# A fused attention and mixture-of-experts kernel: the routing's small VectorE operations cut and regrouped

**Profiler page.** The page is one execution under the profiler, slowest core; times in us unless marked ns, Lnnn a source line. Parts: engine busy times, 40 slices in busy tenths (PEclk is TensorE's granted clock), DMA queues, the critical chain, the costliest instruction groups (busy, mean ns, idle before and its releaser), DMA issues.

```text
span 852.8 us, 15404 instructions
## 1 busy us (share of the span) xinstructions
PE 838.9 (98%) x4868; PEld 744.4 (87%) x4869; DVE 499.0 (59%) x995; ACT 422.2 (50%) x776; POOL 402.5 (47%) x293
## 2 busy tenths in 40 slices
PE   7999999999999999999999999999999999999998
PEld 6899999999999888888887888888888888999997
DVE  7788877888877887322232222222276776676664
ACT  3777777777777763212111211111145665564554
POOL 8554445555877104648959959577532030000000
PEclk9999999999999999999999999999999999999999
DMA  5112211142232015987645545363444020000101
GB/s 146 53 43 62 64 42 42 42 142 67 92 130 102 1 56 181 310 298 241 237 151 172 197 148 184 118 214 115 155 133 152 1 75 27 12 1 0 38 1 38
DMA packets 51521, 91.28 MB, mean 107 GB/s; under 512 B 9376, under 2 KB 18592, under 8 KB 50976
## 3 DMA queue, kind: packets, MB, share of 16 engines
q1 hardware_dynamic: 40832, 67.26, 23.5%
q0 software_dynamic: 3360, 11.01, 4.4%
q10 hardware_dynamic: 7296, 12.59, 4.4%
HBM read 73.78 MB, written 17.06 MB: 107 GB/s over the span
## 4 chain that ended last, share of the span: by engine, by line
PE 89%; DVE 5%; ACT 2%; issue 2%; POOL 2%; DMA 0%; DVEq 0%; POOLq 0%; ACTq 0%
PE ps L1640 10%; PE ps L1642 10%; PE ps L1641 10%; PE ps L1460 5%; PE ps L1490 5%; PE ps L1506 4%; PE ps L1508 4%; PE ps L1507 4%; PE ps L1491 4%; PE ps L1766 4%; PE ps L1767 4%; PE ps L1765 4%; PE ps L1752 3%; PE ps L1750 3%; PE ps L1751 3%; PE ps L1679 2%
## 5 line engine op out<-in xcount | busy, mean ns | idle before, releaser
L639 POOL TENSOR_TENSOR W<-stage,W 128x2048 fp32r<-128x2048 f32 x32 | 147.3, 4602 | 2.6
L1023 DVE TENSOR_REDUCE mx<-ps 128x1 f32<-128x384 f32 x225 | 119.6, 551 | 17.8 <-PE ps L1460 17.8
L1035 DVE TENSOR_TENSOR pl__80<-ps,ph 128x576 fp32r<-128x576 f32 x144 | 108.0, 750 | 33.5 <-ACT ps L793 33.4
L788 ACT ACTIVATE ph<-ps 128x576 fp32r<-128x576 f32 x144 | 93.9, 652 | 53.5 <-PE ps L1491 52.4
L793 ACT ACTIVATE ps<-ps 128x576 f32<-128x576 f32 x144 | 93.5, 649 | 0.0
L1506 PE MATMUL ps<-ph,vs 128*65 128x288 f32 x288 | 86.1, 299 | 0.4 <-ACT ot L747 0.4
L862 ACT CAST hh<-ps 128x512 fp32r<-128x512 f32 x50 | 26.9, 590 | 119.2 <-PE ps L1679 115.2
L1490 PE MATMUL ps<-qat,kt 128*128 128x288 f32 x288 | 83.8, 306 | 1.3 <-ACT qbt L740 0.6
L1508 PE MATMUL ps<-ph,vs 128*65 128x288 f32 x288 | 84.8, 294 | 0.0
L1507 PE MATMUL ps<-pl__80,vs 128*65 128x288 f32 x288 | 84.6, 294 | 0.0
L1640 PE MATMUL ps<-W,xh 128*128 (+1 forms) x200 | 80.4, 402 | 1.3 <-POOL W L639 0.7
(11 more groups left out here) (220 smaller groups left out, 1960.8 us busy)
## 6 DMA issues: line engine op xcount, KB each, us to landing
stage<-in_moe_w_dram SPq DMA_DIRECT2D x32, 1024.0 KB
y_slots<-ys ACTq DMA_DIRECT2D x25, 256.0 KB
x_slots<-ring SPq DMA_DIRECT2D x22, 256.0 KB
xs<-x_slots ACTq DMA_DIRECT2D x22, 256.0 KB
kn<-in_k_dram SPq DMA_DIRECT2D x16, 288.0 KB, 3.3
vn<-in_v_dram SPq DMA_DIRECT2D x16, 288.0 KB, 2.8
stage<-in_moe_w_in_dram SPq DMA_DIRECT2D x4, 1024.0 KB
stage<-in_moe_w_out_dram SPq DMA_DIRECT2D x4, 1024.0 KB
```

What stands on the lines that cost most here:

```text
L639: pl.tensor_tensor(W[:, slot, 1, part], stage[:, j % 2, :], W[:, slot, 0, part].bitcast(F32), ALU.subtract).then_inc(w_ready, 1)
L1023: ve.tensor_reduce(mx3[:, i:i + 1], ps[:, bank_of(hh, ("m", i)), 0:PIECE], AX_X, ALU.max).then_inc(m_ev, 1)
L1035: ve.tensor_tensor(pl_[:, j % 3, :].rearrange("p (a n) -> p a n", a=2), ps[:, 2 * s_par(hh, j):2 * s_par(hh, j) + 2, 0:HQ], ph[:, j % 3, : ...
```

**Old kernel.**

- time, median of 3 runs: 856.22 us (854.05 to 857.81)
- profiled execution, own time: 854.54 us
- its span: 852.8 us
- TensorE busy: 838.9 us, 98%
- VectorE busy: 499.0 us, 59%
- ScalarE busy: 422.2 us, 50%
- GpSimd busy: 402.5 us, 47%
- chain that ended last: PE 89%, DVE 5%, ACT 2%, issue 2%, POOL 2%

**Computes.**

```python
q_pool = q.reshape(B, H, S // 2, 2, D).mean(axis=3)          # B, H, S, D = 2, 8, 1152, 64
scores = q_pool @ k.T / sqrt(D); attn = exp(scores - max); attn /= attn.sum() + 1e-9
x = (attn @ v) -> rows of 8 heads, 1152 x 512
noisy = x @ w_gate + log1p(exp(x @ w_noise)) * noise         # 8 experts
top2 = the two largest of noisy; weights = softmax of the two (sum + 1e-9)
y = sum over the two experts e: weight * relu(x @ w1[e]) @ w2[e]    # 512 -> 1024 -> 512
h = y @ w_in; out = (h * cos(h)) @ w_out                     # 512 -> 2048 -> 512
```

**Change tried.**

- `o_out` has no operation of its own for the 1e-9 of the denominator: ScalarE adds it, as a bias by row, when it moves the turned output's source (`o_move`). The last head's source is moved and turned in two parts.
- The last head's shares are added to a sum of the heads before it in one addition, and its rows are divided later (`o_rows`), behind the scan.
- The noise product is split, so that two operations instead of three stand behind the logarithm. The indices are compared as they are, without a cast to float; their tail is filled beforehand. The gap of the best two is taken later.
- The first batch's selection is built inside the last cycle, its row operations are spread over the stage, and TensorE makes two of the first tile's products ahead of the last turn.
- The places of batch 1 are computed before the counts of tiles; the table's base is read out of one array with a leading zero. Two `warm` calls are left out and one is halved. ScalarE takes its `away` operations of batch 0 and one of two weight copies in another place.

The diff, without the declarations of names and buffers:

```diff
@@ -744,8 +743,16 @@
                 g = 2 * p + hh
                 act.wait_ge(av_done, KC * (g + 1))
                 at_least(act, ot_done, g)
-                sc.copy(ot[0:D + 1, 0:SQ].rearrange("p (a n) -> p a n", a=2), ps[0:D + 1, 4:6, 0:HQ]
-                        ).then_inc(ot_ev, 1)
+                sc.activation(ot[0:D + 1, 0:SQ].rearrange("p (a n) -> p a n", a=2), ps[0:D + 1, 4:6, 0:HQ],
+                              ACT.Identity, bias=epsc[0:D + 1, 0:1]).then_inc(ot_ev, 1)
+
+            def last_o_move():
+
+                act.wait_ge(av_done, KC * NHEAD)
+                act.wait_ge(ot_done, NHEAD - 1)
+                for a in range(2):
+                    sc.activation(ot[0:D + 1, a * HQ:(a + 1) * HQ], ps[0:D + 1, 4 + a, 0:HQ], ACT.Identity,
+                                  bias=epsc[0:D + 1, 0:1]).then_inc((half_ev, ot_ev)[a], 1)
 
             def soft_noise(b):
 
@@ -811,16 +818,19 @@
                 cycle(p, 2, True, True, True)
             cycle(NHEAD // 2 - 1, 1, True, True, True, False)
             cycle(NHEAD // 2 - 1, 2, True, False, True, False)
-            o_move(NHEAD // 2 - 1, 1)
-
-
-            def rows_of(b):
+            last_o_move()
+
+
+            def away_of(b):
 
                 act.wait_ge(place_done, b + 1)
                 for c in range(QC):
                     i = b * QC + c
                     sc.activation(away[:, i, :], iota_p[:, :], ACT.Abs, scale=-1.0, bias=place_f[:, 0, 1, i:i + 1]
                                   ).then_inc(away_done, 1)
+
+            def rows_of(b):
+
                 for c in range(QC):
                     i = b * QC + c
                     act.wait_ge(away_done, b * QC + c + 1)
@@ -833,14 +843,15 @@
                 act.wait_ge(stage_in[j % 2], 16 * (j // 2 + 3))
                 sc.copy(W[:, 1, 0, j * WPIECE:(j + 1) * WPIECE], stage[:, j % 2, :]).then_inc(wh_done, 1)
 
+            away_of(0)
             soft_noise(1)
             rows_of(0)
+            act.wait_ge(ot_done, NHEAD)
+            act.wait_ge(wh_done, WPIECES)
+            high_w(0)
             act.wait_ge(gap_done, 2)
             sc.activation(e2[:, :], gap[:, :], ACT.Exp).then_inc(e2_done, 1)
-            act.wait_ge(ot_done, NHEAD)
-            act.wait_ge(wh_done, WPIECES)
-            for j in range(2):
-                high_w(j)
+            away_of(1)
             rows_of(1)
 
 
@@ -908,6 +919,7 @@
                     move_x(t + 2, more, stored)
 
             move_x(0)
+            high_w(1)
             relu_a(0)
             move_x(1)
             tile_steps(0, first=True, more=0, stored=1)
@@ -991,7 +1003,7 @@
             low_pad = qb[:, :, :, D:P].rearrange("p a c d -> p (a c) d")
             rest = [(vs[:, :, :, 0, D:D + 1].rearrange("p a c d -> p (a c) d").bitcast(F32), 1.0),
                     (vs[:, :, :, 1, D:D + 1].rearrange("p a c d -> p (a c) d").bitcast(F32), 0.0),
-                    (ot[:, :], 0.0), (turner[D:D + 1, :, D + 1:TURN], 0.0), (nz[:, :, :], 0.0), (ones[:, :], 1.0),
+                    (ot[:, :], 1.0), (epsc[0:D, :], 0.0), (epsc[D:D + 1, :], 1e-9), (turner[D:D + 1, :, D + 1:TURN], 0.0), (nz[:, :, :], 0.0), (ones[:, :], 1.0),
                     (halfpi[:, :], pi / 2), (roundc[:, :], ROUND), (keep[:, :, 1:RT], 1.0), (keep[:, :, 0:1], 0.0)]
             assert len(first) == FIRST_FILLS and len(first + rest) == FILLS - 3
             for dst, value in first:
@@ -1042,24 +1054,24 @@
                 g = 2 * p + hh
                 dve.wait_ge(ot_done, g + 1)
                 at_least(dve, rinv_done, g)
+                at_least(dve, o_norm, g)
                 turned = ps[:, bank_of(hh, ("o", 0)), 0:QC * TURN].rearrange("p (c d) -> p c d", c=QC)
-                ve.tensor_scalar(den_o[:, :], turned[:, :, D], 1e-9, None, ALU.add).then_inc(den_done, 1)
-                at_least(dve, o_norm, g)
-                dve.wait_ge(den_done, g + 1)
-                ve.reciprocal(rinv[:, :], den_o[:, :]).then_inc(rinv_done, 1)
+                ve.reciprocal(rinv[:, :], turned[:, :, D]).then_inc(rinv_done, 1)
                 dve.wait_ge(rinv_done, g + 1)
-                o_rows = x[:, :, bass.ds(g * D, D)]
-                by_head = rinv[:, :].unsqueeze(2).to_broadcast([P, QC, D])
+                by_share = rinv[:, :].unsqueeze(2).to_broadcast([P, QC, 2 * E])
                 share = shares[:, bass.ds(g, 1), :, :].rearrange("p o c e -> p (o c) e")
-                by_share = rinv[:, :].unsqueeze(2).to_broadcast([P, QC, 2 * E])
                 if last:
                     then(ve.tensor_tensor(share, turned[:, :, D + 1:TURN], by_share, ALU.mult))
-                    ve.tensor_reduce(lg[:, QC:RT, :], shares[:, NHEAD - 2:NHEAD + 1, :, :].rearrange("p h c e -> p c e h"),
-                                     AX_X, ALU.add).then_inc(lg_copied, 1)
-                    ve.tensor_tensor(o_rows, turned[:, :, 0:D], by_head, ALU.mult).then_inc(o_norm, 1)
-                else:
-                    ve.tensor_tensor(o_rows, turned[:, :, 0:D], by_head, ALU.mult)
-                    ve.tensor_tensor(share, turned[:, :, D + 1:TURN], by_share, ALU.mult).then_inc(o_norm, 1)
+                    ve.tensor_tensor(lg[:, QC:RT, :], shares[:, NHEAD, :, :], shares[:, NHEAD - 1, :, :], ALU.add
+                                     ).then_inc(lg_copied, 1)
+                    return
+                ve.tensor_tensor(share, turned[:, :, D + 1:TURN], by_share, ALU.mult)
+                o_rows(g, turned)
+
+            def o_rows(g, turned):
+
+                ve.tensor_tensor(x[:, :, bass.ds(g * D, D)], turned[:, :, 0:D],
+                                 rinv[:, :].unsqueeze(2).to_broadcast([P, QC, D]), ALU.mult).then_inc(o_norm, 1)
 
             iota_b = iota_e[:, :].unsqueeze(2).to_broadcast([P, E, QC])
 
@@ -1071,16 +1083,16 @@
 
                 c = cols_of(b)
                 dve.wait_ge(lg_copied, b + 1)
-                then(ve.tensor_scalar(zr[:, c, :], lg[:, c, E:2 * E], 0.0, None, ALU.max))
+                dve.wait_ge(noise_in, 64)
+                then(ve.scalar_tensor_tensor(zr[:, c, :], lg[:, c, E:2 * E], 0.0, nz[:, c, :], ALU.max, ALU.mult))
+                then(ve.tensor_tensor(noisy[:, c, :], zr[:, c, :], lg[:, c, 0:E], ALU.add))
 
             def noisy_logits(b):
 
                 c = cols_of(b)
-                dve.wait_ge(noise_in, 64)
                 dve.wait_ge(lnz_done, b + 1)
-                then(ve.tensor_tensor(zr[:, c, :], zr[:, c, :], lnz[:, c, :], ALU.add))
-                then(ve.tensor_tensor(zr[:, c, :], zr[:, c, :], nz[:, c, :], ALU.mult))
-                then(ve.tensor_tensor(noisy[:, c, :], zr[:, c, :], lg[:, c, 0:E], ALU.add))
+                then(ve.tensor_tensor(zr[:, c, :], lnz[:, c, :], nz[:, c, :], ALU.mult))
+                then(ve.tensor_tensor(noisy[:, c, :], noisy[:, c, :], zr[:, c, :], ALU.add))
 
             def top_two(b):
 
@@ -1088,24 +1100,28 @@
                 for i in range(b * QC, (b + 1) * QC):
                     last = ve.max(top[:, i, :], noisy[:, i, :])
                 then(last)
+
+            def second_gap(b):
+
+                c = cols_of(b)
                 ve.tensor_tensor(gap[:, c], top[:, c, 1], top[:, c, 0], ALU.subtract).then_inc(gap_done, 1)
 
             def top_index(b):
 
                 for i in range(b * QC, (b + 1) * QC):
-                    last = ve.max_index(topi[:, i, :], top[:, i, :], noisy[:, i, :])
+                    n = QTAIL if i == (b + 1) * QC - 1 else P
+                    last = ve.max_index(topi[0:n, i, :], top[0:n, i, :], noisy[0:n, i, :])
                 then(last)
 
             def members(b):
 
                 c = cols_of(b)
-                then(ve.tensor_copy(topf[:, :, c].rearrange("p n i -> p i n"), topi[:, c, 0:2]))
-                then(ve.memset(topf[QTAIL:P, :, (b + 1) * QC - 1], 99.0))
                 for n in range(2):
-                    last = ve.tensor_tensor(onehot[:, n, :, c], topf[:, n, c].unsqueeze(1).to_broadcast([P, E, QC]), iota_b,
+                    last = ve.tensor_tensor(onehot[:, n, :, c], topi[:, c, n].unsqueeze(1).to_broadcast([P, E, QC]), iota_b,
                                             ALU.is_equal)
                 then(last)
-                then(ve.tensor_tensor(member[:, :, c], onehot[:, 0, :, c], onehot[:, 1, :, c], ALU.add))
+                ve.tensor_tensor(member[:, :, c], onehot[:, 0, :, c], onehot[:, 1, :, c], ALU.add).then_inc(member_done, 1)
+                dve.wait_ge(member_done, b + 1)
 
             def running(b):
 
@@ -1135,9 +1151,9 @@
                 last.then_inc(place_done, 1)
                 dve.wait_ge(place_done, b + 1)
 
-            def rows_of(b):
-
-                for i in range(b * QC, (b + 1) * QC):
+            def rows_of(tiles):
+
+                for i in tiles:
                     ve.tensor_scalar(row_of[:, 0, i, :], iota_p[:, :], place_f[:, 0, 0, i:i + 1], tok[:, i:i + 1],
                                      ALU.is_equal, ALU.mult)
 
@@ -1168,9 +1184,11 @@
```

(75 more changed lines are left out.)

**Forecast.** TensorE was taken to bound both sides of the routing, where a chain of small VectorE operations sets the time. Terms of 1.1, 0.4, 0.3 and 0.1 us sum to 1.9; 856.2 less 1.9 is 854.3 us, range 851.8 to 857.0.

**Effect.** New time over old: 0.9967, so close to no change.

| | before | after |
|---|---|---|
| median | 855.02 us (13 runs, 853.72 to 857.81) | 852.37 us (13 runs, 850.39 to 854.57) |
| profiled execution, own time | 854.54 us | 852.61 us |
| its span | 852.8 us | 850.9 us |
| ratio | | 0.9967, 95% interval 0.9956 to 0.9978 |

The ratio is 2.8 us of 855, between 1.9 and 3.8 us: faster, by less than half a per cent. The median is 1.9 us under the 854.3 us forecast. Of that 1.2 us is the starting point: the forecast took 856.2 us for the kernel before, the median of three runs, and over 13 runs it is 855.0 us.

What follows compares the result with a forecast made beforehand.

Steps and rivals of the forecast that it cites:

- The sum: Routing between attention and experts: the terms taken off VectorE's chain make 1.9 us, which the expert stage should pass on unchanged.
- Inside the heads, nothing: Inside the 16-head loop, where TensorE is the bound: what the change takes from VectorE should be worth nothing.
- The denominator: Behind the last head: the denominator's operation goes from VectorE's chain, 0.17 us.
- the output turned in two parts with the first batch's selection moved up: Last head: its shares start some 0.3 us sooner; three row operations put in front take the rest of that gain.
- The addition in place of the reduction and one noise operation less: Chain behind the last head: about half of the 0.44 us reduction and one noise operation of 0.21 us go.
- The gap, the cast and the fill: Chain behind the last head: the gap (about 0.2 us), the indices' cast (0.18) and its fill (about 0.1) go.
- The row operations spread out: Ahead of the second selection: five row operations of 1.26 us are spread out, others take their place; about 0.4 us won.
- Places ahead of counts: Before the table product: ScalarE's second rows begin about a microsecond sooner, but VectorE's chain is then last; 0.1 us, at most 0.3.
- The other side: Start of the experts: thinner filler products or the later store cost TensorE clock or a wait; some 5 us added, 861 us.
- The later store: Activation store: starts some 3 us later, behind the second head's division, but the gathers wait for the table anyway.

**Why the prediction was right.**

**The sum.** It had TensorE bounding the kernel on both sides of the routing, and 1.9 us taken off the path in between. The main cause of the measured gain is that: the table product starts 2.52 us sooner behind the end of attention (15.87 us before, 13.35 after; 13.33 in a second trace). The ratio of the times gives 2.8 us, with 1.9 to 3.8 as its interval, and from the table product on TensorE works without a break long enough to absorb it. Five extra small operations put on the path moved the table product by 0.92 us and the time by 1.7 to 3.0 us, so by no less; the surplus there is unexplained. The forecast of 1.9 us lies at the lower end of the interval: right in kind, and a quarter to a third too small. That the two traced executions are 1.9 us apart (spans of 852.8 and 850.9 us) is chance: 2.5 us less in the stage and 1.5 less in the expert tiles stand against 1.6 more by a fall of the clock and 0.5 more elsewhere.

**Inside the heads, nothing.** It said that operations taken from VectorE in the 16 heads are worth nothing. With the denominator's operation alone removed in all heads the ratio was 0.9998 (0.9985 to 1.001); if each had counted, it would have been 4 us.

**The sizes of the terms.** The forecast's terms and the steps of the table product's start, one by one. What was put back or taken out alone is said; the rest is read from the traces of the two kernels.

- The denominator (0.17 us) and the output turned in two parts with the first batch's selection moved up (0.3 us): forecast about 0.5 us. Measured 0.47 up to the reciprocal. With the output in one part again 0.23 us were lost, and the denominator's removal alone brought 0.16.
- The addition in place of the reduction and one noise operation less: forecast 0.4 us, measured 0.50 between the reciprocal and the best two.
- The gap, the cast and the fill: forecast about 0.5 us, measured 0.42.
- The row operations spread out: forecast 0.4 us, though its own terms (1.26 us less 0.5, 0.2 and one row operation of 0.25) make 0.3; measured 0.50, in which the rank product made ahead of the scan has an unknown part. Behind it 0.19 us that I had not counted, the size of the subtraction for the table's base that the change also leaves out.
- Places ahead of counts: forecast 0.1 us, at most 0.3. Measured 0.44 between the slot table's start and the table product's, and 0.31 lost when the order was put back with four idle products. This is the term that was read too low: in the kernel before TensorE waited not for VectorE's slot table but for ScalarE's rows and then started, 0.49 us behind the slot table's end; after, it starts 0.05 us behind it (321.69 and 321.74). I had counted only the distance of the two ends, 0.34 us, and taken off from it again; the other 0.1 us is that TensorE started 0.15 us behind ScalarE's end before and 0.05 behind VectorE's after. The halved idle products belong here too: with four of them again the table product started 0.12 us later.

Of the 0.6 us by which the stage gained more than forecast, 0.34 come from this last term and 0.19 from the subtraction.

**The other side.** I named thinner idle products that cost the clock as the way to be slower, by 5 us. The fall of the clock does happen: in the first trace of the kernel after it is at half for some 3.4 us from 324.5 us on, and costs 1.6 us. But the unchanged kernel has it as well. A second trace of it has the clock at 0.50 to 0.52 between 326 and 332 us, which cost 2.8 us up to the first result of the experts' first layer, and over all runs with a clock on record the mean clock is 0.9982 for both kernels (59 runs of before, 25 of after; means of the times 855.56 and 852.78 us). So no cost of the change shows in the mean, and the 5 us were too high for one fall: no trace has one of that price. The spread does differ: a mean clock below 0.9975 have 11 of the 59 runs and 11 of the 25, a mean clock of 1.0 have 13 and 10. Whether the change makes falls rarer and deeper stays open. The Trainium skill, "TensorE: Matmul & The Clock Gate", section "What's actually happening", says that the gate's window is free-running, and that the point of the change at the start varies with where in the window the first product lands. Falls in the middle that differ from execution to execution fit that, without showing it: the same program had no fall in one execution and one of 2.8 us in the next.

**The later store** of the second batch, 3.1 us later on its queue (311.96 and 315.06 us), delayed nothing, as forecast: its traffic ends by 320 us in the windows (0.21 of the DMA engines from 319 to 320 us, nothing in the next), and the indirect loads wait for the table, which is there at 324 us.

**Left open.** At clock 1.0 the two kernels are 3.6 us apart (median 854.71 of 13 runs, 851.14 of 10), and below 0.9975 only 1.3 (855.39 and 854.13, 11 runs each). The stage explains 2.5 of it; the expert tiles' step of 12.25 or 12.29 us, which changes between executions and over 22 tiles makes 0.9 us, and a wait of up to 0.6 us at the third tile are of the right size to make such differences, but nothing here ties them to the clock. A third part changes too, and the mean clock doesn't show it: attention ends between 307.84 and 310.41 us in the traces that have no fall on record before it. In two of these, whose mean clock is 1.0, the first six products of keys with queries took 2.29 us instead of the 1.31 of the kernel before, at a granted clock of 1.00 on record. So executions with a mean clock of 1.0 differ here by over 2 us in attention alone, nearly as much as the change is worth. Each run's own trace would be needed.

**What to carry to other kernels.**

Where a stage of small dependent operations lies between two stretches that TensorE bounds, add up starts, not busy times: an operation of 0.17 us holds the chain for 0.2, and the same operation elsewhere is worth nothing. Look at which engine really released the next stage, and count from its end. When the stage has shrunk, look at the chain again: with five row operations moved behind the slot table, the table product started 0.9 us sooner and the chain through the stage was TensorE's alone. The times do not yet show that gain apart: the ratio to before is 0.9959 (0.9943 to 0.9976) against 0.9967 (0.9956 to 0.9978) of the change itself.

A gain that a single trace shows or hides should be looked for in a second trace of the same program first; two theories, each well matched by the first traces, fell to that: that the thinner idle products let the clock fall, and that the place of VectorE's instructions in the program sets the time of an expert tile.

**What the runs showed of the hardware.**

- The granted clock fell from 2.4 to 1.2 GHz at two places of the same programs in some executions and not in others: around 20 to 28 us (three of 14 traces), in one of them behind two stretches of 2 us in which TensorE was busy for 1.05 and 1.23 us, and behind the table product (six of 14). A mean clock of 1.0 have 13 of 59 runs of before, 10 of 25 of after, and 9 of the 12 of the two versions with idle products in TensorE's waits between 17 and 20 us; of the 7 of the same version without these, 2, and of 6 of after with the last output turned in one part, 5.
- A mean clock of 1.0 does not mean full rate throughout: near 10 us of the span six products took 2.29 us in two traces and 1.31 or 1.32 in the other twelve, with a granted clock of 1.00 on record in all.
- An expert tile of 48 products with 512 columns and 12 turning ones takes 12.25 us in some executions and 12.29 in others, the same for all middle tiles of one execution. Of the 14 traces 7 have the shorter and 7 the longer, and both kernels have shown both.
- Five small casts took 1.02 us on the chain for 0.17 us busy each. The Trainium skill, "VectorE: DVE Perf Modes", section "The TRN2 errata — SBUF-src ops pay a fixed extra latency per instruction", says that an operation with its source in on-chip memory (SBUF) pays a fixed cost each time, so that many small ones pay it many times. The trace agrees that a large part is fixed: 0.17 us for 8 columns, 0.20 for the 40 columns of the noise's multiplication, 0.24 for the 80 of the addition. That SBUF is the reason it doesn't show: the operation that reads 8 columns of counts from the accumulators takes 0.16 us.
